# A later release for the GpSimd scatters of an attention, mixture-of-experts and MLP kernel

**Profile.** The page is one execution under the profiler, slowest core; times in us unless marked ns, Lnnn a source line. Parts: engine busy times, 40 slices in busy tenths (PEclk is TensorE's granted clock), DMA queues, the critical chain, the costliest instruction groups (busy, mean ns, idle before and its releaser), DMA issues.

```text
span 646.3 us, 17139 instructions
## 1 busy us (share of the span) xinstructions
PE 624.6 (97%) x6460; PEld 545.4 (84%) x6460; DVE 395.2 (61%) x1070; ACT 321.2 (50%) x674; POOL 90.9 (14%) x160
## 2 busy tenths in 40 slices
PE   6899997999999999999999999999999999999997
PEld 5788885877788788988888898888889988898886
DVE  3678888111111224877777689777776888777753
ACT  4799984111112224745555557555555574444433
POOL 5323554511111111000000004000000040000000
PEclk9999999899999999999999999999999999999999
DMA  9877869899997875212222216222222242222002
GB/s 157 173 169 168 216 187 341 282 348 320 308 319 255 297 213 192 85 37 92 91 74 71 59 55 213 73 77 83 81 68 64 64 163 67 68 71 72 20 0 98
DMA packets 114899, 93.56 MB, mean 145 GB/s; under 512 B 63660, under 2 KB 90800, under 8 KB 114832
## 3 DMA queue, kind: packets, MB, share of 16 engines
q1 hardware_dynamic: 105152, 79.00, 42.2%
q0 software_dynamic: 3648, 11.00, 4.4%
q10 hardware_dynamic: 6032, 2.68, 1.8%
HBM read 80.08 MB, written 12.97 MB: 144 GB/s over the span
## 4 chain that ended last, share of the span: by engine, by line
PE 86%; DMA 8%; SPq 3%; issue 1%; ACTq 1%; ACT 0%
PE bank L1098 31%; PE av L1040 28%; PE bank L999 7%; PE av L1011 7%; DMA xin<-x_rows 6%; PE av L854 2%; SPq L503 2%; PE bank L870 2%; PE bank L810 2%; PE bank L795 2%; PE av L978 1%; DMA w2s<-in_moe_w 1%; PE bank L900 1%; DMA w1s<-in_moe_w 1%; PE av L1027 1%
## 5 line engine op out<-in xcount | busy, mean ns | idle before, releaser
L1098 PE MATMUL bank<-o_hi,g_lo 128*128 128x512 f32 x288 | 114.2, 397 | 0.0
L1098 PE MATMUL bank<-o_hi,g_hi 128*128 128x512 f32 x288 | 114.0, 396 | 0.0
L1098 PE MATMUL bank<-o_lo,g_hi 128*128 128x512 f32 x288 | 113.7, 395 | 0.0
L1040 PE MATMUL av<-xc_hi,w_hi 128*128 128x384 f32 x344 | 89.6, 342 | 0.0
L1040 PE MATMUL av<-xc_hi,w_lo 128*128 128x384 f32 x344 | 88.4, 338 | 0.0
L1040 PE MATMUL av<-xc_lo,w_hi 128*128 128x384 f32 x344 | 88.3, 338 | 0.0
L1779 DVE TENSOR_TENSOR g_lo<-act,g_hi 128x384 fp32r<-128x384 f32 x96 | 53.4, 556 | 43.7 <-ACT g_hi L1343 40.4
L1343 ACT CAST g_hi<-act 128x384 fp32r<-128x384 f32 x96 | 49.4, 514 | 51.5 <-DVE act L1772 49.4
L1040 PEld LDWEIGHTS av<-xc_hi,w_hi 128*128 128x128 f32 x344 | 63.1, 188 | 13.1 <-DVE act L1772 0.9
L999 PEld LDWEIGHTS bank<-xeT,w1s 128*64 128x64 f32 x2176 | 68.6, 142 | 6.1 <-issue 3.8
L1333 ACT ACTIVATE rel<-hq,half 128x384 f32<-128x384 f32 x60 | 37.0, 617 | 70.4 <-DVE hq L1765 70.4
(11 more groups left out here) (182 smaller groups left out, 936.3 us busy)
## 6 DMA issues: line engine op xcount, KB each, us to landing
w1s<-in_moe_w SPq DMA_DIRECT2D x32, 512.0 KB, 5.4
w2s<-in_moe_w SPq DMA_DIRECT2D x32, 512.0 KB, 5.7
wor<-in_moe_w_out SPq DMA_DIRECT2D x24, 512.0 KB, 3.7
wir<-in_moe_w_in SPq DMA_DIRECT2D x24, 256.0 KB, 4.1
wir<-in_moe_w_in SPq DMA_DIRECT2D x48, 128.0 KB, 4.0
qraw<-in_q SPq DMA_DIRECT2D x36, 128.0 KB
vnow<-in_v SPq DMA_DIRECT2D x36, 128.0 KB, 3.6
kraw<-in_k SPq DMA_DIRECT2D x34, 128.0 KB
```

The lines of the kernel that those rows point to most:

```text
L1040: last = pe.matmul(into[:, 0:GN], a[it % 2][:, W_AT[w], c, :], b[:, X_AT[x], c, :], start=(n == 0 and fresh), stop=(n == 3 * XQ * len(pair ...
L1098: last = pe.matmul(bank[tile][:, :], a[c][:, i * P:(i + 1) * P], b[it % 2][:, units(it)[c], :], start=(p == 0 and c in (0, 2) and n == 0), ...
```

**Old kernel.**

| what | value |
|---|---|
| time, median of three | 650.27 us |
| time of the profiled execution | 648.01 us |
| its span | 646.3 us |
| TensorE matmuls busy | 624.6 us (97%) |
| VectorE busy | 395.2 us (61%) |
| ScalarE busy | 321.2 us (50%) |
| GpSimd busy | 90.9 us (14%) |
| expert stage, 123 to 250 us: TensorE busy in its windows | 123.29 of 127 us |
| DMA share from 123 to 190 us | 0.96 to 1.03 |

**Task.**

```python
# attention, window of 64: q, k, v are (4, 8, 576, 64)
scores = scale * np.matmul(q, k.transpose(0, 1, 3, 2))
mask = (rel >= 0) & (rel < 64)
scores = np.where(mask, scores, -1000000000.0)
scores = scores - np.max(scores, axis=-1, keepdims=True)
attn = np.exp(scores)
attn = attn / (np.sum(attn, axis=-1, keepdims=True) + 1e-09)
x = np.matmul(attn, v)                  # then as (2304, 512), a row per token
# experts: w_skip (512), w_gate (512, 8), w1 (8, 512, 1024), w2 (8, 1024, 512)
out = x.copy()
do_compute = x @ w_skip > 0
xc = x[do_compute]
logits = xc @ w_gate
e_idx = np.argmax(logits, axis=1)
gate_w = softmax(logits)[arange, e_idx] # written out in the reference
for e in range(E):
    mask = e_idx == e
    h = np.maximum(xc[mask] @ w1[e], 0.0)
    y[mask] = gate_w[mask, None] * (h @ w2[e])
out[do_compute] = xc + y
# MLP: w_in (512, 2048), w_out (2048, 512)
h = out @ w_in
return (h * np.clip(h + 3.0, 0.0, 6.0) / 6.0) @ w_out
```

**Change tried.** A scatter of the attention stage also waits for the first half of the transposes of the step's probabilities (the count `2 * T - 1` of `s_prt`). In the expert stage the scatter of a tile is issued in the turn of the tile after it, when that tile's first product and the transposes behind it (`s_xet`) are done; the scatter of the last tile stands behind the loop and waits for `yo` alone.

```diff
--- before.py
+++ after.py
@@ -737,6 +737,7 @@
                     keys_before(T)
                 values_before(T)
                 if T >= 10:
+                    pool.wait_ge(s_prt, 2 * T - 1)
                     scatter(T - 10)
             for T in range(NT - 10, NT):
                 scatter(T)
@@ -753,13 +754,20 @@
             pool.wait_ge(s_yst, YS0)
             pool.sem_inc(s_ready, RD0)
             padding(pool, later_pads, s_padp)
+
+            def store(g):
+
+                pool.wait_ge(s_yc, g + 1 + YC0)
+                fixed(pool)
+                pool.indirect_dma_start(out=x_rows.rearrange("n (h c) -> (n h) c", h=2),
+                                        out_offset=bass.IndirectOffsetOnAxis(ap=yrow[:, :], axis=0),
+                                        in_=yo[:, :], in_offset=None, bounds_check=2 * N - 1, oob_is_err=False).then_inc(s_yst, 16)
+
             for e, first, end in expert_tiles(pool, bounds):
-                with pool.Fori(0, end - first) as t:
-                    pool.wait_ge(s_yc, first + t + 1 + YC0)
-                    fixed(pool)
-                    pool.indirect_dma_start(out=x_rows.rearrange("n (h c) -> (n h) c", h=2),
-                                            out_offset=bass.IndirectOffsetOnAxis(ap=yrow[:, :], axis=0),
-                                            in_=yo[:, :], in_offset=None, bounds_check=2 * N - 1, oob_is_err=False).then_inc(s_yst, 16)
+                with pool.Fori(1 if e == 0 else 0, end - first) as t:
+                    pool.wait_ge(s_xet, first + t + 2 + XT0)
+                    store(first + t - 1)
+            store(end - 1)
 
             def take_tokens(G, i):
                 T = G * MT + i
```

**Forecast.** In the expert stage TensorE runs nearly without gaps and weights keep the DMA engines almost full; +2 to +3 us for late landings plus zero in the attention stage gave 652.5 us, 8 chances in 10 for 648.5 to 657.

**Effect.** Change in run time: +0.59%.

With the change the kernel takes 654.51 us (median; 649.81 to 658.58) against 650.18 us for the kernel before on the same chips (645.25 to 657.11). The ratio is 1.0059, 95% interval 1.0041 to 1.0077: 0.6% slower, 3.8 us by the ratio.

What follows compares the result with a forecast made beforehand.

Steps and rivals of the forecast that it cites:

- The chain of the forecast: Expert stage: scatter moves from 205.32 to about 208.8, 3.5 us later, and lands at 213.9, at worst 216.1.
- The bound: Expert stage: VectorE must start its copy into `yo` by 214.8, so a landing time up to about 6.0 us is free.
- five or six too long by 0.7 us: Expert stage: five or six of 16 scatters exceed the bound, by 0.7 us on average, 4 us at most.
- one of 7.3 us: Expert stage: the longest landing puts the next token load and TensorE's second product about 1.2 us later.
- the 2 to 3 us that I took: Expert stage: loss taken for late landings, +2 to +3 us, as some falls where the token load had time to spare.
- The attention stage: Scatter moves from 74.86 to about 76.5; the key copy behind is needed only a step later, so zero.
- The other side: Expert stage: scatter no longer slows token loads, waits of about 0.8 us at five tiles vanish, 646.5 us; faster 0.15.

**Why the prediction was right.**

**The main cause.** The change lets a tile's result lie in the one buffer `yo` until the next tile's first product and transposes are done. The scatter still takes 5.0 us (up to 7.15) to land, so in 16 of 17 tiles the next result is finished 1.03 to 5.21 us behind TensorE's second product; in the kernel before it was 0.65 us in ten of them. Where it is latest, TensorE's next second product, the next token load or the start of the MLP waits for it: the chain that ended last in the changed kernel runs through two such landings. Three groups of runs stand behind this. With the late release of the expert stage alone the kernel took 654.63 us (ratio 1.0053, so 3.4 us), and with the attention wait alone 651.27 us (1.0011). With the write of `yo` held for a whole first product TensorE's second products started 8.8 us late in sum and the kernel took 661.13 us (its scatters left late too, but the waits are for the write), so a late write does stop TensorE. And an extra scatter of the same size beside the token load (652.28 us, ratio 1.0033) was no slower than one sent earlier (653.26 us, 1.0052), so the traffic at the later moment isn't the main cause; the intervals leave it about 1 us. The direct comparison points the same way but isn't clear of noise: with the late release and `yo` freed by copies the kernel took 652.26 us, with the same copies and the early release 651.74.

**The direction and the size.** I forecast 652.5 us, slower, within 648.5 to 657; it is 654.51 us. The chain of the forecast is what the trace shows: a scatter 3.5 us later (5.2 us into the turn instead of 1.7), the same landing times (2.5/5.0/7.1 us against 2.4/5.1/7.3), and the copy into `yo` waiting 97.7 us for landings instead of 66.0.

**The bound was too generous.** I said that a landing of up to 6.0 us would be free, with the next token load leaving 1.59 us behind the transposes. That was read at a tile where the scalar engine casts MLP weights first. In six of the 16 turns the load leaves 1.48 to 1.59 us behind them; in the other ten it left after 0.74 to 1.14 us (200.75 behind 199.75). From the start of the copy into `yo` to that load I had counted 2.0 us, and a late tile shows 1.86 (183.82 to 185.68). With these the bound is near 5.5 us in most turns. Behind sixteen scatters of the changed kernel the copy into `yo` could start after 2.99 to 7.17 us, six of them over 5.5 (5.62, 5.77, 5.94, 6.11, 6.70, 7.17) and three over 6.0. I had estimated five or six too long by 0.7 us; the count came out by luck. With the write held until three quarters of a first product were done nothing should have been lost by the bound, and 2.8 us were lost, though such a hold also makes its own scatter late.

**What a late landing costs.** I had said that one of 7.3 us puts the load and the second product about 1.2 us later. Behind the latest one (7.15 us) the load left 0.39 us later and the second product 0.23 us later, because the transposes of that turn had themselves waited 1.12 us for a token tile. Behind the second latest the turn had a gap of 2.27 us in its first product and nothing was late. So the 2 to 3 us that I took for the late landings don't show in the trace as such.

**The term that was missing.** The end of the stage has its own wait, which I didn't look at. VectorE wrote the last tile's result 2.1 us behind the last second product instead of 0.6, and the MLP's subtractions stand behind it. From the last second product to the end of the span it is 395.15 to 395.36 us in the two traces with the change's late release, against 394.46 to 394.60 where the last write is in time: 0.6 to 0.9 us. Added to my 2 to 3 us this comes to about the measured 3.8, but as only about 0.9 us of those 2 to 3 can be found in the trace, the size came out by luck in part.

**The attention stage.** I put its wait at zero, as the key copy behind the scatter is only needed a step later. With that wait alone the kernel took 651.27 us, ratio 1.0011 with an interval from 0.9983 to 1.0038; a loss up to 2.5 us isn't excluded by it, but the two kernels with the late release, with and without the attention wait, took 654.51 and 654.63 us.

**The other side.** The way to a faster kernel was that the scatter had slowed the token loads and would now stand behind them. I had counted waits of about 0.8 us at five tiles; the trace of the kernel before has three, of 0.78, 0.39 and 0.78 us, so there was less to win than I said. TensorE's waits for token tiles were 2.86 us with the late release, 1.95 us in the kernel before and 0.17 us in the one with the attention wait alone; nothing was saved.

**What stays open.** Of the 3.8 us, the traces place 0.6 to 0.9 at the end of the stage, about 0.5 in second products that started late, and 0.3 to 0.4 in a token load that left late and that TensorE then waited for: 1.4 to 1.8 in all. TensorE's waits for token tiles are 0.9 us longer in sum than in the kernel before, but four of the changed kernel's five (0.39, 1.12, 0.23 and 0.36 us) were for loads that left as early as before and took long to land. Some cost of the scatter beside the load isn't excluded by that. The rest can't be placed: traces of one kernel differ by about as much. In the profiled execution of the changed kernel one such difference was large: TensorE stood 2.27 us in a first product for "issue", from 168 to 170 us the granted clock was 0.50 (the lower level, 1.2 GHz), and the second product behind the gap took 5.29 us instead of 3.60. Kernels with the early release have such gaps too (2.31 us in the one with the attention wait alone), so it isn't put down to the change.

**The landing time.** The Trainium skill, "DMA: Bandwidth & Descriptors", section "Anatomy of one DMA — SWDGE (gpsimd) path", gives about 2.0 us fixed and the bytes over 436 GB/s. An estimate by that page of the Trainium skill for 133,120 bytes is 2.3 us. In the kernel before, the two scatters that flew while the DMA share was 0.09 and 0.14 took 2.45 and 2.40 us, which agrees; the other 15, at a share of 0.8 to 1.1, took 4.08 to 7.32 us, which doesn't, and the measurement decides. The same page of the Trainium skill, section "Issuing engines are not separate DMA queues", says that DMAs run on the same 16 engines and interleave, whichever engine issued them. I take from it that a scatter sent later is not cheaper as long as the weights stream; the two extra-scatter runs agree, with 653.26 us for the early and 652.28 us for the late one.

**What to carry to other kernels.**

Before a store is released later, ask what its landing frees. In these runs the moment of an extra store made no difference that could be measured, but the buffer's hold time grows by the whole delay, with the landing under load (5.0 us at the median, up to 7.15) still behind it, and here the turn of 7.7 us had only 5.5 us left for that landing. Read the bound at the tightest of the turns, not at one in which another wait happens to give room, and look at the last turn by itself: what stands behind its write is other work.

**What was not expected of the hardware.**

An extra scatter of 133 KB per turn, which no other engine waits for, cost 3.2 us over 17 turns when sent early (653.26 against 650.08 us, ratio 1.0052, 1.0026 to 1.0078) and 2.5 us when sent late (652.28 against 649.82 us, ratio 1.0033): an estimate of 0.15 to 0.19 us each, in a stage whose DMA engines are nearly full. Not all of it is traffic: in the early one the first real scatter stood behind an extra one in GpSimd's queue and started 4.2 us behind its write instead of 2.9. The moment in the turn at which it was sent made no difference that can be measured.

GpSimd started each late scatter 1.39 to 1.45 us behind the start of the transposes that released it, so about 1.0 us behind their end. In the kernel before, a scatter started 0.88 us behind the end of the write that released it, so nearly all of this is paid at either moment.
